# Fused attention, channel mix and low-rank block on one core: where weight pieces, mix sums and first loads stand in the order

### What is the reference?

```python
def sm_attn(qq, kk, vv):
    a = softmax(scale * qq @ kk.T)          # 8 heads of 64
    return a @ vv
x = sm_attn(q, sm_attn(p, k, v), sm_attn(p, k, v))     # p: 32 packed rows per head

xk = mu_k * x + (1 - mu_k) * x_prev         # x_prev: x one row later
xr = mu_r * x + (1 - mu_r) * x_prev
kk = relu(xk @ w_k)                         # 512 -> 1024
x  = sigmoid(xr @ w_r) * (kk * kk @ w_v)    # 1024 -> 512

u   = x + (x.transpose(0, 2, 1) @ U @ V).transpose(0, 2, 1)   # U: 576 x 32, V: 32 x 576
out = u + relu(u @ w_ch1) @ w_ch2           # 512 -> 2048 -> 512
```

### What was edited?

Several items move; the arithmetic on the inputs is the same.

- Late pieces: one every 4 entries of phase B from entry 3 on (ws_hi at entry e, ws_lo and ws_store at e + 1), instead of one every 3 or 4 entries from entry 8 on with ws_lo one spot and ws_store two spots later. Their loads stay on GpSimd and their two buffers remain.
- Early pieces: one every 9/5 slots from slot 3, instead of every 7/5 slots from slot 4; the store one slot sooner; their loads are issued by SyncE (ws_load) and no longer by GpSimd.
- Sums over tokens: "g" of a chunk's second tile moves from its last slot to slot 1 of the next chunk; the "x2s" of the third tile and the "g" behind it move later too; the last ones fall into the first entries of phase B.
- The last chunk's b_loads, b_v, "u" and "us" items move one slot later, and the "us" items are packed closer towards slot 16.
- First loads: the first p is loaded by GpSimd and not by SyncE; ScalarE issues the first v loads only once k tiles 1 and 3 have landed.
- Weights of phase A: the two splits after norm1 move behind the first mix and its split, and GpSimd waits for that split (x_lo 2) before the low part of the fifth weight chunk.
- TensorE: 88 transposes of the identity into a bank that nobody reads, after the "scores2" of batch 0, and 32 after its "outB".

```diff
--- before.py
+++ after.py
@@ -74,7 +74,10 @@
 RW, RH = 11, 3
 MIX_AT = (9, 10, 12, 14)
 
-WEIGHTS_AFTER = {"scores2": 1, "sm1": 3, "norm1": 2}
+WEIGHTS_AFTER = {"scores2": 1, "sm1": 3}
+
+
+IDLE_TURNS = {(0, "scores2"): 88, (0, "outB"): 32}
 
 
 FIRST, MIDDLE, LAST = range(3)
@@ -126,9 +129,13 @@
     for at, slot in enumerate(SLOTS):
         s = c * NSLOT + at
         items.append(slot)
-        if at == (2 if c == 2 else 0) and (c > 0 or kind != FIRST):
+        if at == (4 if c == 2 else 2) and (c > 0 or kind != FIRST):
             items.append(("x2s", 3 * c - 1, 0) if c > 0 else ("x2s", 8, -1))
-        if c == 2 and at == 1:
+        if at == 1 and (c > 0 or kind != FIRST):
+            items.append(("g", 3 * c - 2, int(c == 0), 0) if c > 0 else ("g", 7, 1, -1))
+            if c == 2:
+                items.append(("g_evac", 0, 0))
+        if c == 2 and at == 3:
             items.append(("g", 4, 1, 0))
         if at in (NSLOT - 4, NSLOT - 2):
             items.append(("x2s", 3 * c + (at == NSLOT - 2), 0))
@@ -136,16 +143,12 @@
             items += [("attn", n, step) for step in plan.get(s, ())]
             for step in plan.get(s - 1, ()):
                 items += loads_after(n, step)
-        if at == 4 and c == 0 and kind != FIRST:
+        if at == 5 and c == 0 and kind != FIRST:
             items += [("g", 8, 1, -1), ("g_evac", 1, -1)]
-        if at == 3 + c and c > 0:
+        if at == (5 if c == 1 else 7) and c > 0:
             items.append(("g", 3 * c - 1, c - 1, 0))
         if at == NSLOT - 3:
             items.append(("g", 3 * c, int(c == 2), 0))
-        if at == NSLOT - 1:
-            items.append(("g", 3 * c + 1, int(c == 2), 0))
-            if c == 1:
-                items.append(("g_evac", 0, 0))
         if not last_chunk:
 
             at0 = (12, 13, 14, 15) if kind == FIRST and c == 0 else MIX_AT
@@ -160,11 +163,10 @@
             items += PIECE_ITEMS.get(s, [])
         if last_chunk:
 
-            items += {4: [("b_loads",)], 6: [("b_v",)], 7: [("u", 0, 0), ("u", 0, 1)], 8: [("u", 0, 2), ("u", 0, 3)],
-                      9: [("u", 0, 4), ("u", 0, 5), ("b_ring",)], 10: [("u", 0, 6), ("u", 0, 7)],
-                      11: [("us", 0, 0), ("us", 0, 1)], 12: [("us", 0, 2), ("us", 0, 3)], 13: [("us", 0, 4), ("us", 0, 5)],
-                      14: [("us", 0, 6), ("us", 0, 7)], 15: [("us", 0, 8), ("us", 0, 9), ("us", 0, 10)],
-                      16: [("us", 0, 11), ("us", 0, 12), ("us", 0, 13)]}.get(at, [])
+            us = lambda *ks: [("us", 0, k) for k in ks]
+            items += {5: [("b_loads",)], 7: [("b_v",)], 8: [("u", 0, 0), ("u", 0, 1)], 9: [("u", 0, 2), ("u", 0, 3)],
+                      10: [("u", 0, 4), ("u", 0, 5), ("b_ring",)], 11: [("u", 0, 6), ("u", 0, 7)],
+                      12: us(0, 1), 13: us(2, 3), 14: us(4, 5, 6), 15: us(7, 8, 9), 16: us(10, 11, 12, 13)}.get(at, [])
     return items
 
 
@@ -195,10 +197,14 @@
 
     plan = {}
     for n in range(PIECES - LATE):
-        at = 4 + 7 * n // 5
+        at = 3 + 9 * n // 5
+        if n == 0:
+            plan.setdefault(0, []).extend([("ws_load", m) for m in range(SLOTS_P)])
+        elif n + SLOTS_P - 1 < PIECES - LATE:
+            plan.setdefault(at, []).append(("ws_load", n + SLOTS_P - 1))
         plan.setdefault(at, []).append(("ws_hi", n))
         plan.setdefault(at + 1, []).append(("ws_lo", n))
-        plan.setdefault(at + 3, []).append(("ws_store", n))
+        plan.setdefault(at + 2, []).append(("ws_store", n))
     return plan
 
 
@@ -230,22 +236,18 @@
 LAST_SUM = {"11": "Y", "22": "X", "12": "Z", "21": "X"}
 
 
-LATE_SPOTS = [(0, 1, 1), (0, 1, 5), (0, 2, 2), (0, 2, 6), (0, 3, 1), (0, 3, 5)] + [(1, 0, e) for e in range(3, 19, 3)] + [(1, 0, 21), (1, 0, 24)]
+def late_items(e):
+
+
+    n, rest = divmod(e - 3, 4)
+    if e < 3 or n >= LATE or rest > 1:
+        return []
+    n += PIECES - LATE
+    return [("ws_hi", n)] if rest == 0 else [("ws_lo", n), ("ws_store", n)]
 
 
 U_SPOTS = [(0, 1), (0, 4), (1, 1), (1, 4), (2, 5), (3, 1), (3, 3), (3, 5)]
 TURN_AT = (5, 11, 17, 23)
-
-
-def late_pieces(spot):
-
-
-    at = LATE_SPOTS.index(spot)
-    items = []
-    for kind, after in (("ws_store", 2), ("ws_lo", 1), ("ws_hi", 0)):
-        if 0 <= at - after < LATE:
-            items.append((kind, PIECES - LATE + at - after))
-    return items
 
 
 def pair_plan(p, left, turns):
@@ -256,8 +258,9 @@
         for i in range(NU):
             for pos in range(NPROD):
                 items.append(("m1", g, i, pos))
-                if p == 0 and g == 0 and i == 0 and pos < 3:
-                    items += [[("x2s", 8, PAIRS - 1)], [("g", 8, 1, PAIRS - 1)], [("g_evac", 1, PAIRS - 1)]][pos]
+                if p == 0 and g == 0 and i == 0 and pos < 4:
+                    items += [[("g", 7, 1, PAIRS - 1)], [("x2s", 8, PAIRS - 1)], [("g", 8, 1, PAIRS - 1)],
+                              [("g_evac", 1, PAIRS - 1)]][pos]
                 if i > 0 and pos < 2:
                     items += [("t", g, i - 1, 2 * pos), ("t", g, i - 1, 2 * pos + 1)]
                 elif pos < 2 and left:
@@ -267,8 +270,8 @@
                           6: [("relu", g, i, 2), ("c21", g, i)]}[pos]
                 if g == 0 and pos == 3 and turns:
                     items += turns.pop(0)
-                if p == 0 and g == 0 and (0, i, pos) in LATE_SPOTS:
-                    items += late_pieces((0, i, pos))
+                if p == 0 and g == 0:
+                    items += late_items(NPROD * i + pos)
                 if g == 0 and i == 1 and pos == 0 and p < NB - 1:
                     items.append(("x_load", p + 1, 0))
                 if g == 1 and p < NB - 1 and (i, pos) in U_SPOTS:
@@ -282,8 +285,8 @@
         for e in range(NPROD * NU):
             pos, i = divmod(e, NU)
             items.append(("m2", g, pos, i))
-            if p == 0 and g == 0 and (1, 0, e) in LATE_SPOTS:
-                items += late_pieces((1, 0, e))
+            if p == 0 and g == 0:
+                items += late_items(NPROD * NU + e)
             if g == 0 and e in TURN_AT and turns:
                 items += turns.pop(0)
             if e < 2:
@@ -356,7 +359,7 @@
         self.z_early = None
         self.z_in = [sem(f"z_in{i}") for i in range(ZS)]
         self.z_early_in = [sem(f"z_early_in{i}") for i in range(KQ - ZS)]
-        self.p_in, self.v_in = sem("p_in"), sem("v_in")
+        self.p_first_in, self.p_in, self.v_in = sem("p_first_in"), sem("p_in"), sem("v_in")
         self.kq_ok, self.p_scaled, self.pT_ok = sem("kq_ok"), sem("p_scaled"), sem("pT_ok")
         self.s1_ps, self.a_ps, self.pv_ps = sem("s1_ps"), sem("a_ps"), sem("pv_ps")
         self.pp_ps, self.s2_ps = sem("pp_ps"), sem("s2_ps")
@@ -1199,7 +1202,7 @@
     def piece_loads(n):
         return 3 if piece_no(n)[0] else 2
 
-    def load_piece(pool, n):
+    def load_piece(eng, n):
 
         slot, _ = piece_slot(n)
         product, g, i, half = piece_no(n)
@@ -1207,13 +1210,13 @@
         fa, fb = (2 * NU * g + i) * P, (2 * NU * g + NU + i) * P
         if product == 0:
             rows = w1.rearrange("(k c p) f -> p c k f", k=2, c=2, p=P)[:, half, :, :]
-            pool.dma_start(r[:, 1:5:3, :], rows[:, :, fa:fa + P]).then_inc(piece_in[slot], 16)
-            pool.dma_start(r[:, 0:8:7, :], rows[:, :, fb:fb + P]).then_inc(piece_in[slot], 16)
+            eng.dma_start(r[:, 1:5:3, :], rows[:, :, fa:fa + P]).then_inc(piece_in[slot], 16)
+            eng.dma_start(r[:, 0:8:7, :], rows[:, :, fb:fb + P]).then_inc(piece_in[slot], 16)
         else:
             cols = lambda f: w2[f:f + P, :].rearrange("p (k j n) -> p j k n", k=2, j=2)[:, half, :, :]
-            pool.dma_start(r[:, 1, :], cols(fa)[:, 0, :]).then_inc(piece_in[slot], 16)
-            pool.dma_start(r[:, 0, :], cols(fa)[:, 1, :]).then_inc(piece_in[slot], 16)
-            pool.dma_start(r[:, 4:8:3, :], cols(fb)).then_inc(piece_in[slot], 16)
+            eng.dma_start(r[:, 1, :], cols(fa)[:, 0, :]).then_inc(piece_in[slot], 16)
+            eng.dma_start(r[:, 0, :], cols(fa)[:, 1, :]).then_inc(piece_in[slot], 16)
+            eng.dma_start(r[:, 4:8:3, :], cols(fb)).then_inc(piece_in[slot], 16)
 
     def pool_piece(pool, n):
         slot, turn = piece_slot(n)
@@ -1226,15 +1229,15 @@
         pool.wait_ge(piece_sum, 4 * n + 3)
         nc.gpsimd.tensor_tensor(r[:, 6, :], r[:, 4, :], r[:, 3, :], ALU.subtract).then_inc(piece_sum, 1)
 
-    def pool_pieces(pool, first, end, slots):
-        for n in range(first, first + slots - 1):
-            load_piece(pool, n)
-        for n in range(first, end):
+    def late_pieces(pool):
+        first = PIECES - LATE
+        load_piece(pool, first)
+        for n in range(first, PIECES):
             pool_piece(pool, n)
-            if n + slots - 1 < end:
+            if n + 1 < PIECES:
                 if n > first:
                     pool.wait_ge(piece_lo, n)
-                load_piece(pool, n + slots - 1)
+                load_piece(pool, n + 1)
 
```

(28 more changed lines are left out.)

### What did one profiled run look like?

One profiled execution on the slowest core, in us unless ns is written; L12 is line 12 of the kernel. 1 busy time (PEld: TensorE's weight loads), 2 busy tenths in 40 slices (PEclk: granted clock), 3 DMA queues, 4 the chain that ended last, 5 costly groups with the idle time before them and its releaser, 6 DMA issues.

```text
span 1501.2 us, 21219 instructions
## 1 busy us (share of the span) xinstructions
PE 1342.2 (89%) x7592; PEld 1139.1 (76%) x7592; DVE 946.9 (63%) x1549; ACT 699.6 (47%) x1240; POOL 228.6 (15%) x294
## 2 busy tenths in 40 slices
PE   2379999999999997799666999999999999899997
PEld 1268787788878886587444878888788879799996
DVE  2666668666676756636444486756866586467756
ACT  1445465454445553544322454445544554355543
POOL 2700000000000049813432020001100010011000
PEclk9589999999999999899877999999999999999999
DMA  7733243333322048764855757876687668977986
GB/s 149 175 79 73 67 87 80 80 56 75 73 66 59 8 136 272 233 212 139 273 172 184 241 166 212 235 210 205 174 245 217 204 186 245 256 243 237 265 275 163
DMA packets 372454, 252.47 MB, mean 168 GB/s; under 512 B 249280, under 2 KB 286176, under 8 KB 372352
## 3 DMA queue, kind: packets, MB, share of 16 engines
q1 hardware_dynamic: 361056, 235.58, 55.9%
q0 software_dynamic: 4960, 13.79, 3.0%
q10 hardware_dynamic: 6336, 1.77, 0.5%
HBM read 201.25 MB, written 49.81 MB: 167 GB/s over the span
## 4 chain that ended last, share of the span: by engine, by line
PE 68%; DVE 11%; DMA 6%; SPq 4%; POOL 4%; issue 3%; ACT 3%; ACTq 0%; DVEq 0%; POOLq 0%
PE bank L1036 22%; PE bank L1118 19%; PE bank L778 11%; PE bank L792 7%; PE bank L757 3%; SPq L1288 3%; DVE mixed L730 2%; DMA w_parts<-late_out 2%; DVE hid_parts L1142 2%; DMA w_ring<-w_parts 2%; PE bank L861 1%; PE bank L931 1%; ACT mixed L717 1%; DMA late_raw<-in_moe_w_ch 1%; DVE acc L1161 1%
## 5 line engine op out<-in xcount | busy, mean ns | idle before, releaser
L1118 PE MATMUL bank<-hid_parts,w_ring 128*128 128x512 f32 (+1 forms) x1680 | 373.9, 381 | 41.8 <-DVE hid_parts L1142 30.1
L1118 PEld LDWEIGHTS bank<-hid_parts,w_ring 128*128 128x128 f32 x1680 | 312.2, 194 | 101.9 <-issue 53.8
L1036 PE MATMUL bank<-u_parts,w_ring 128*128 128x512 f32 (+1 forms) x1680 | 357.6, 370 | 13.8 <-ACT hid_raw L1046 6.8
L1036 PEld LDWEIGHTS bank<-u_parts,w_ring 128*128 128x128 f32 x1680 | 307.2, 189 | 54.4 <-issue 15.3
L1142 DVE TENSOR_TENSOR hid_parts<-hid_raw,hid_parts 128x512 fp32r<-128x512 f32 (+1 forms) x280 | 186.5, 673 | 97.0 <-ACT hid_parts L1136 93.6
L1136 ACT ACTIVATE hid_parts<-hid_raw 128x512 fp32r<-128x512 f32 (+1 forms) x280 | 163.2, 587 | 145.4 <-PE bank L1118 142.5
L778 PE MATMUL bank<-xk_hi,wk_hi 128*128 128x384 f32 x384 | 133.4, 347 | 13.5 <-DVE xk_lo L749 8.9
L778 PE MATMUL bank<-xk_lo,wk_hi 128*128 128x384 f32 x384 | 130.9, 341 | 0.0
L778 PE MATMUL bank<-xk_hi,wk_lo 128*128 128x384 f32 x384 | 130.8, 341 | 0.0
L792 PE MATMUL bank<-wv_hi,k_hi 128*128 128x512 f32 x288 | 116.2, 404 | 0.4 <-DVE k_lo L828 0.4
L792 PE MATMUL bank<-wv_lo,k_hi 128*128 128x512 f32 x288 | 114.9, 399 | 0.0
(11 more groups left out here) (155 smaller groups left out, 1921.7 us busy)
## 6 DMA issues: line engine op xcount, KB each, us to landing
w_ring<-w_parts SPq DMA_DIRECT2D x560, 256.0 KB, 3.7
w_parts<-piece_out SPq DMA_DIRECT2D x20, 896.0 KB, 5.0
w_parts<-late_out SPq DMA_DIRECT2D x12, 896.0 KB, 5.5
x_scratch<-x SPq DMA_DIRECT2D x36, 256.0 KB, 2.0
kq_parts<-in_k SPq DMA_DIRECT2D x120, 72.0 KB, 2.6
kq_parts<-in_q SPq DMA_DIRECT2D x112, 72.0 KB, 2.2
v_rows<-in_v SPq DMA_DIRECT2D x56, 128.0 KB
out_dram<-acc SPq DMA_DIRECT2D x84, 64.0 KB, 3.0
```

The costliest lines, as they stand in the source:

```text
L1036: last = nc.tensor.matmul(to, wring[:, e % RW, ct, a, :], uc[:, pos, b, ct, 0:w], start=(pos in FRESH and ct == 0 and a == 0 and b == 0), ...
L1118: last = nc.tensor.matmul(role(st, j, BANK_OF[pos])[:, 0:w], wring[:, e % RW, j, a, :], hid[:, no % RH, b, 0:w], start=(pos in FRESH and i ...
```

### How long did it take before?

| what | before |
|---|---|
| median of 3 runs | 1506.16 us (1502.21 to 1509.39) |
| profiled execution | 1503.87 us, span 1501.2 us |
| TensorE (PE) busy | 1342.2 us, 89% of the span |
| VectorE (DVE) busy | 946.9 us, 63% |
| ScalarE (ACT) busy | 699.6 us, 47% |
| GpSimd (POOL) busy | 228.6 us, 15% |
| mean granted TensorE clock | 0.959 of full speed |

### What did the forecast say?

TensorE was taken to idle while ScalarE stood in order behind pieces, and to wait for x2s low parts. Terms 18 + 16 + 4 + 3 = 41 us off 1506; predicted 1466 us, range 1450 to 1486.

### Did it help?

Run time went down by 3.0%.

The changed kernel takes 1460.68 us in the median, against 1506.2 us before: the ratio is 0.9696, with a 95% interval from 0.9666 to 0.9726, which is 45.5 us or 3% faster. Its profiled execution took 1460.02 us, with a span of 1458.0 us. The forecast was 1466 us. One of the four executions of the changed kernel took 1906.75 us at a mean granted clock of 0.66, where the other three had 0.98; the ratio is of the other three, and no trace shows what slowed that one.

The account below looks back on a forecast made before the run.

Parts of the forecast that it names:

- the head: Kernel start: fewer issues ahead of k loads, no GpSimd sums beside the first mix, TensorE clock kept up; about 3 us.
- The late term: Late pieces: waits for stores go, GpSimd's loads and sums remain at about 8.3 us a piece; 18 us off.
- The mix-sum term: Sums over tokens, phase A and its end: "g" items find their operand x2s ready; 16 of 20.4 us off.
- The early term: Early pieces: the load issues leave GpSimd and the slots are wider; about 4 us off.
- The way to slower: Transposes delay first batch, late weight splits and blocked SyncE starve slots, pieces stay GpSimd-slow: about 1516 us; slower 0.02.

### Why the time was forecast well and its parts were not

**The outcome.** The kernel went from 1506.2 to 1460.68 us, and 1466 us had been forecast, from terms of 18, 16, 4 and 3 us. Direction and main place were right. Most of the gain comes from the late pieces, where the low part and the store of a piece now follow right behind its high part: with that alone, the kernel before took 1476.4 us against 1504.7. Of the terms, the late pieces were put at half of what they measured, the sums over tokens brought nothing, the early pieces were put at a third of what they measured, and the head kept nothing. That the sum still came within 5 us of the 45.5 measured is luck: two terms that were too small made up for one that was not there.

**Main cause: where the low part and the store of a late piece stand.** In the kernel before, ScalarE makes the high part of a late piece into one of two buffers, and the store that frees the buffer was placed in the item group of the high part that wants the buffer again, two pieces on. The low part stood one piece on, and SyncE, which takes its items in the same order, issued ring loads (weights for TensorE) between the two: the first high part starts at 707.2 us, its low part at 712.8 and its store at 718.0. ScalarE therefore waited for a store in nine of the twelve pieces, 63.5 us in all or 7.1 us each (5.5 us from issue to landing), and came late to the splits that TensorE's m2 matmuls need, for which TensorE waited 27.8 us.

The runs with parts of the change bear this out. With low part and store moved to the entry behind the high part, at the old distance, the kernel took 1476.4 us against 1504.7; with the earlier start and the wider distance alone, low part and store left one and two pieces on, it took 1514.6 us against 1505.4. With all of the late part it took 1468.7 us against 1505.4. TensorE's wait for those splits goes with it: 9.9, 30.3 and 8.5 us. So 28 of the 37 us come from the place of low part and store; the new entries without it cost 9 us. The low part and the store were moved together, and no run parts the two.

**The late term was mis-sized: 18 us forecast, 34 us measured.** The prediction said that the waits for stores would go and that GpSimd, with its loads and sums, would then set the pace, and that is so: ScalarE's waits there are 30.8 us for GpSimd's sums and none for a store. But it put a piece at 8.3 us, and it took 7.36 us (88.3 us for twelve). The step that failed is the 14 us that it took off the 114.8 us for waits on stores and low parts; 26.5 us came off. GpSimd's idle time for VectorE's low part fell from 12 us to none (5.48 + 3.77 + 1.35 + 1.35 before), its idle time for loads to land from 51.6 to 41.5 us, and the rest of the 26.5 is in its sums and issues. The other miss is the end: from the last sum to the next stage group passed 19.0 us before and 11.4 us after, 7.6 us less, where some 4 us had been counted. 26.5 + 7.6 make the 34 us by which this stretch shrank, counted from GpSimd's first late load. Of TensorE's time in it, some 8 us are matmuls at a higher granted clock (0.95 against 0.84), a gain that the prediction had no term for.

**The mix-sum term was wrong: 16 us forecast, none measured.** The waits of TensorE for the low part of x2s (the split of the layer's output that each sum over tokens reads), 20.4 us in all, were read as the price of where the sums stood. With the sums alone moved, the kernel took 1507.6 us against 1505.4, no change that can be measured, and 12.8 of 13.8 us of those waits were still there. With the early pieces alone moved, 2.2 us of them were left. The operand came late because ScalarE, which makes its high part, stood in order behind a piece; the wait was named after the last engine in the chain. The 6.6 us outside the piece slots, which the prediction counted too, are in both traces to the tenth (4.9 us from 200 to 300 us, 1.7 us from 400 to 500 us). No run has the sums moved on top of the new piece slots, so a gain of a microsecond or two there stays open.

**The early term was mis-sized: 4 us forecast, 12 us measured.** The early pieces alone gave 1493.2 us against 1505.4, a ratio of 0.9913 (0.9883 to 0.9944). At the start of chunk 11 they had brought 21.7 us, about the 20 us that the prediction gave to the sums and to them together. Some 12 us of it were lost again at once, 10 of them in one wait: SyncE may load the x tiles of phase B only once all early pieces have been stored. In the changed kernel it comes out of that wait at 641.1 us, 7.5 us sooner than before (648.6), but TensorE is 20.5 us further on, so that the first u matmul now waits. The chain of waits of the changed kernel shows this, from the last sums to the first u matmul:

```profile
631.92 0.67 POOL piece_raw L1230
635.00 0.60 DVE x2s_lo L875
635.60 1.01 DVE piece_out L1256
636.63 4.33 DMA w_parts<-piece_out
643.43 0.60 SPq L1388
644.14 7.47 DMA x_tiles<-x_scratch
651.86 1.08 PE bank L934 x4
```

The prediction had not looked at this path. That the wait for all stores makes the hole is read from this chain, and from a wait at the same place in the two runs with nothing but the early part changed: 10.0 us with the loads on SyncE, 7.7 us with GpSimd still issuing them. SyncE came out of its wait for the stores 8.2 and 4.7 us sooner than before there, and the first u matmul started 9.3 and 6.4 us sooner. No run takes the wait away. With the new slots and GpSimd still issuing the loads, the kernel took 1499.7 us against 1504.7, so the slots bring some 5 of the 12 us and, by subtraction, the move of the loads to SyncE the rest.

**The head: 3 us forecast, nothing kept.** The first scores start at 13.4 instead of 20.5 us, as k now arrives ahead of v. But ScalarE now starts on the v loads at 10.67 us (6.25 before) and issues them until 23.1 us, so that its first exponential starts at 24.39 us where it started at 23.52, and the first product with v at 29.72 us where it started at 26.73. The step that the prediction left out is this price of holding the v loads back. The mix is quicker and the first k matmuls run at the full clock, but batch 1's scores wait for its k tiles until 71.49 us (70.55 before), which takes back both. At the first v matmul the changed kernel is 1.7 us behind. The head was not run by itself; the three parts that were add up to 12.2 + 36.8 - 2.2 = 46.8 us of 45.5, which leaves about 1 us of loss for it, if the parts add up; that is within what the runs resolve. Which of its pieces cost or gave how much stays open.

**The way to slower.** It named a delay of the first batch by the added transposes, of the slots behind the weight splits, and a SyncE queue blocked by piece loads. A loss of 1.7 us at chunk 0 is there, but the transposes do not show in it: they end at 48.9 and 59.9 us, and what TensorE does next waits for VectorE until 51.19 and 60.19 us. SyncE's queue did hold up the first u matmul, but behind the last stores and not behind piece loads. GpSimd does set the pace of the late pieces, at 7.36 us a piece.

### What carries over to other kernels?

A store that frees a buffer belongs right behind the work that fills it. Where it was placed beside the work that wants the buffer again, its full landing (5.5 us) was paid at nine of twelve turns, and spreading the turns cost 9 us more. In a kernel whose engines walk a fixed order, a wait names the last link: before moving the consumer, look at what its producer stood behind. When one stage is made faster, look at once for what the next stage waits for, as its loads may hang on the end of something that has not moved.

### What did the runs show of the hardware?

**VectorE slows beside GpSimd.** VectorE's four multiply-adds of the first mix took 5.67 us before, while GpSimd made low parts of weights, and 2.21 us after, when GpSimd waits for the split behind them. GpSimd's work moved behind it, and two squares of VectorE then took 6.30 us that took 2.08 us before (of which GpSimd's last low part still covered 1.2 us; later in that trace one square takes 0.56 us). VectorE's timeline, the mix before and after, and the squares before and after:

```profile
54.70 5.67 DVE L730 SCALAR_TENSOR_TENSOR mixed<-x,mu,mixed 128x384 f32<-128x384 f32 x4 [1.38 <-ACT mixed L717]
```

```profile
56.97 2.21 DVE L733 SCALAR_TENSOR_TENSOR mixed<-x,mu,mixed 128x384 f32<-128x384 f32 x4 [1.38 <-ACT mixed L720]
```

```profile
70.42 2.08 DVE L835 TENSOR_TENSOR square<-square 128x384 f32<-128x384 f32 x2
```

```profile
71.36 6.30 DVE L838 TENSOR_TENSOR square<-square 128x384 f32<-128x384 f32 x2
```

In the stretch of the last row GpSimd is in low parts until 76.76 us, in the last two from 72.07 us on. The Trainium skill, page "SBUF — State Buffer", section "SBUF: two separate sides", says that the two engines share one pair of ports as an exclusive lock, held for a whole instruction, when VectorE has two inputs in SBUF and the GpSimd instruction reads SBUF. The trace agrees in size: the mix took 3.5 us longer before, and GpSimd's low parts, of 2.35 us each, overlap it for 3.4 us (until 55.73 us, and from 57.61 to 59.94 us), with a scaling of 0.85 us between them.

**TensorE's clock rose with what it did before.** Between 36 and 48 us TensorE was busy for 0.47 us before, with a granted clock of 0.50 (1.2 GHz). With the identity transposes it was busy throughout, with a granted clock of 1.00 (2.4 GHz), and the first k matmuls start 0.17 us apart at 60 us where they started 0.32 us apart. How much of the whole time this bought was not run by itself; the next scores waited for a load until 71.49 us all the same (70.55 before).
